# Regrouped probabilities with one run a partition, and inverse totals turned by TensorE

## What was changed

`turned` and `gathered` (with the lower part that lies in the same place) get the group of 32 columns, or of 32 rows, as their first free dimension, ahead of the key tiles. One of the sixteen transfers then reads and writes one run of 6 x 128 floats in each of its 32 partitions, where it read and wrote six runs of 128 floats. The transposition writes, the rounding and the subtraction read, and TensorE's lower sum reads, through patterns with one more dimension; `probs_t_hi` keeps its layout. The sums, still guarded by 1e-9 on VectorE, are transposed by TensorE (128 x 4 to 4 x 128, in the PSUM bank of the queries), the reciprocal is taken from there a few slots later than before, and the transfer to DRAM writes four rows of 128 floats in place of 512 single elements.

```diff
--- before.py
+++ after.py
@@ -88,7 +88,6 @@
     KEY_PARTS = [(0, TKEYS), (TKEYS, TKEYS), (2 * TKEYS, P), (2 * TKEYS + P, P)]
     POOL_BANKS, KEY_BANKS, VALUE_BANKS = [0, 1, 6, 2], [3, 4, 5, 6], [7, 7, 4, 7]
     TILES = B * SB
-    KEY_BLOCKS = KEYS // BLK
     GROUPS = P // BLK
     PARTS = 3
     PART_TILES = KT // PARTS
@@ -136,7 +135,6 @@
     row_mean = put("row_mean", [P, P // R], F32)
     neg_max = put("neg_max", [P, SUB], F32)
     total = put("total", [P, 2 * SUB], F32)
-    inverse = put("inverse", [P, 2 * SUB], F32)
     max_parts = put("max_parts", [P, 2], F32)
     x_out = [put(f"x_out{n}", [P, TOK], F32) for n in range(2)]
 
@@ -168,12 +166,13 @@
     turned, gathered, probs_t_lo = [[], []], [[], []], [[], []]
     for b in range(B):
         for n in range(2):
-            turned[b].append(put(f"turned{b}_{n}", [P, KEY_BLOCKS, P], F32,
+            turned[b].append(put(f"turned{b}_{n}", [P, GROUPS, KT, P], F32,
                                  turned_at[b] + n * CHUNK_BYTES))
         for n in range(3):
             at = gathered_at[b] + n * CHUNK_BYTES
-            gathered[b].append(put(f"gathered{b}_{n}", [P, KT, TOK], F32, at))
-            probs_t_lo[b].append(put(f"probs_t_lo{b}_{n}", [P, KT, TOK], F32R, at))
+            gathered[b].append(put(f"gathered{b}_{n}", [P, GROUPS, KT, P], F32, at))
+            probs_t_lo[b].append(put(f"probs_t_lo{b}_{n}", [P, GROUPS, KT, P], F32R, at))
+    inverse = [put(f"inverse{n}", [SUB, P], F32) for n in range(2)]
     q_second_rows = put("q_second_rows", [P, TOK], F32, gathered_at[0] + CHUNK_BYTES)
     put_keys(0, gathered_at[1] + CHUNK_BYTES)
     pooled_t = put("pooled_t", [P, KEYS], F32)
@@ -238,6 +237,7 @@
     piece1_ps = banks(4, TOK).rearrange("p (a b) -> p a b", a=2)
     pool1_ps = banks(4, TKEYS)
     q_ps = banks(5, TOK)
+    total_ps = q_ps[0:SUB, 0:P]
     x1_ps = [banks(7, TOK), banks(6, TOK)]
 
     def part_of(bank, n):
@@ -310,6 +310,7 @@
     max_ready = sem("max_ready")
     exp_done = sem("exp_done")
     total_guarded = sem("total_guarded")
+    total_turned = sem("total_turned")
     inverse_ready = sem("inverse_ready")
     turned_made = sem("turned_made")
     regrouped = [sem(f"regrouped{n}") for n in range(2)]
@@ -356,6 +357,14 @@
 
         return slice(i * PART_TILES, (i + 1) * PART_TILES)
 
+    def flat(x):
+
+        return x.rearrange("p k t -> p (k t)")
+
+    def upper_part(c, i):
+
+        return probs_t_hi[c % 2][:, part_tiles(i), :].rearrange("p k (a t) -> p a k t", a=GROUPS)
+
     def by_tile(x, order):
 
         if order == "groups":
@@ -428,20 +437,19 @@
                     sp.wait_ge(values_summed, c - 2)
                 if c == CB + 1:
                     sp.wait_ge(piece_made, 4)
-                src = turned[b][n][:, :, :].rearrange("p (k f) t -> p k f t", f=GROUPS)
                 for a in range(GROUPS):
                     for f in range(GROUPS):
                         sp.dma_start(
-                            gathered[b][c % 3][f * BLK:(f + 1) * BLK, :, a * P:(a + 1) * P],
-                            src[a * BLK:(a + 1) * BLK, :, f, :]).then_inc(regrouped[n], 16)
+                            flat(gathered[b][c % 3][f * BLK:(f + 1) * BLK, a]),
+                            flat(turned[b][n][a * BLK:(a + 1) * BLK, f])
+                        ).then_inc(regrouped[n], 16)
 
             def save_inverse(c):
 
                 n = c % 2
                 sp.wait_ge(inverse_ready, c + 1)
-                sp.dma_start(inverse_dram[c].rearrange("(j p) -> p j", p=P),
-                             inverse[:, n * SUB:(n + 1) * SUB],
-                             allow_slow_non_contiguous=True).then_inc(inverse_saved[n], 16)
+                sp.dma_start(inverse_dram[c].rearrange("(j p) -> j p", p=P),
+                             inverse[n][:, :]).then_inc(inverse_saved[n], 16)
 
             def save_x1(c):
                 sp.wait_ge(x1_ready, c + 1)
@@ -554,8 +562,9 @@
 
                 b, t = c // CB, part_tiles(i)
                 pool.wait_ge(probs_hi_ready, c * PARTS + i + 1)
-                nc.gpsimd.tensor_tensor(probs_t_lo[b][c % 3][:, t, :], gathered[b][c % 3][:, t, :],
-                                        probs_t_hi[c % 2][:, t, :].bitcast(F32),
+                nc.gpsimd.tensor_tensor(probs_t_lo[b][c % 3][:, :, t, :],
+                                        gathered[b][c % 3][:, :, t, :],
+                                        upper_part(c, i).bitcast(F32),
                                         ALU.subtract).then_inc(probs_lo_ready, 1)
 
             def unscale_piece(m):
@@ -718,7 +727,7 @@
                         else:
                             pe.wait_ge(probs_lo_ready, c * PARTS + i + 1)
                     last = nc.tensor.matmul(x1_ps[c % 2], v_hi[b][:, t, :],
-                                            probs_t_lo[b][c % 3][:, t, :],
+                                            probs_t_lo[b][c % 3][:, :, t, :],
                                             start=False, stop=t == KT - 1)
                 if t == KT - 1:
                     last.then_inc(values_summed, 1)
@@ -738,10 +747,19 @@
                     last = nc.tensor.transpose(dst[:, w], rows[:, w], ident[:, :])
                 last.then_inc(q_transposed, 1)
 
+            def turn_totals(c):
+
+                pe.wait_ge(total_guarded, c + 1)
+                pe.wait_ge(q_lo_ready, min(c + 3, CHUNKS))
+                nc.tensor.transpose(total_ps, total[:, c % 2 * SUB:(c % 2 + 1) * SUB],
+                                    ident[:, :]).then_inc(total_turned, 1)
+
             def next_queries(c):
 
                 pe.wait_ge(q_loaded, 16 * (c - 1))
                 pe.wait_ge(q_lo_ready, c)
+                if c >= 3:
+                    pe.wait_ge(inverse_ready, c - 2)
                 transpose_queries(c, q_blocks, q_ps)
 
             def project_keys(n):
@@ -851,10 +869,14 @@
                         pe.wait_ge(w_split, WEIGHT_PIECES)
                     pe.wait_ge(exp_done, TILES - 1 + i)
                     up1(i, i, 0)
+                    if i == 1:
+                        turn_totals(CHUNKS - 1)
                 if s >= VALUES_SLOT:
                     sum_values(*divmod(s - VALUES_SLOT, SUB))
                 if s % SUB == 2 and s // SUB + 2 < CHUNKS:
                     next_queries(s // SUB + 2)
+                if s % SUB == 1 and s > SUB:
+                    turn_totals(s // SUB - 1)
                 t, m = divmod(s - POOL_SLOT, POOL_GAP)
                 if 0 <= t < HT and m < POOL_SLOTS:
                     pool_late_rows(t * POOL_SLOTS + m)
@@ -863,6 +885,7 @@
             sum_values(CHUNKS - 3, PARTS)
             for i in range(PARTS):
                 sum_upper(CHUNKS - 2, i)
+            pe.wait_ge(inverse_ready, CHUNKS)
             up1(2, 2, 0)
             sum_lower(CHUNKS - 2, range(KT))
             for i in range(PARTS):
@@ -961,7 +984,7 @@
                 if s >= 2:
                     act.wait_ge(turned_made, s - 1)
                 if s % SUB == 0 and c >= 2:
-                    act.wait_ge(inverse_ready, c - 1)
+                    act.wait_ge(total_turned, c - 1)
                 j = c % 2 * SUB + s % SUB
                 nc.scalar.activation(probs[s % 2][:, :], scores[s % 2], ACT.Exp,
                                      bias=neg_max[:, s % SUB:s % SUB + 1],
@@ -974,7 +997,7 @@
                     act.wait_ge(regrouped[c % 2], REGROUPED * (c // 2 + 1))
                     if c >= 2:
                         act.wait_ge(values_summed, c - 1)
-                nc.scalar.activation(probs_t_hi[c % 2][:, t, :], gathered[b][c % 3][:, t, :],
+                nc.scalar.activation(upper_part(c, i), gathered[b][c % 3][:, :, t, :],
                                      ACT.Copy).then_inc(probs_hi_ready, 1)
 
             def store_x1(c):
@@ -1185,21 +1208,26 @@
                     dve.wait_ge(part_copied, HT)
                 if j == 0 and c >= 2:
                     dve.wait_ge(regrouped[c % 2], REGROUPED * (c // 2))
+                dst = turned[c // CB][c % 2][:, :, :, j * BLK:(j + 1) * BLK]
                 nc.vector.transpose(
-                    turned[c // CB][c % 2][:, :, j * BLK:(j + 1) * BLK].bitcast(U32),
-                    probs[s % 2][:, :].bitcast(U32).rearrange("p (k t) -> p k t", t=BLK)
+                    dst.rearrange("p f k t -> p k f t").bitcast(U32),
+                    probs[s % 2][:, :].bitcast(U32).rearrange("p (k f t) -> p k f t",
+                                                              f=GROUPS, t=BLK)
                 ).then_inc(turned_made, 1)
 
-            def invert_totals(c):
+            def guard_totals(c):
 
                 cols = slice(c % 2 * SUB, (c % 2 + 1) * SUB)
                 dve.wait_ge(exp_done, (c + 1) * SUB)
                 nc.vector.tensor_scalar(total[:, cols], total[:, cols], 1e-9, None,
                                         ALU.add).then_inc(total_guarded, 1)
+
+            def invert_totals(c):
+
```

(15 more changed lines are left out.)

## What the kernel has to compute

```python
kv_pool = kv.reshape(B, H // r, r, W // r, r, C).mean(axis=(2, 4))
k = v = kv_pool.reshape(B, -1, C) @ w_sr
s = (1.0 / np.sqrt(C)) * (q @ k.transpose(0, 2, 1))
a = np.exp(s - s.max(-1, keepdims=True))
a /= a.sum(-1, keepdims=True) + 1e-09
x = (a @ v).reshape(B * N, C)           # 24576 tokens of 128
h = x @ w1_in;  x = (h * np.cos(h)) @ w1_out            # 128 -> 2048 -> 128
h = x @ w2_in;  y = (h * sigmoid(1.702 * h)) @ w2_out   # 128 -> 2048 -> 128
```

## Where the time went without the edit

| what | value |
|---|---|
| time, median of 3 (lowest, highest) | 2986.73 us (2985.21, 2989.27) |
| profiled execution: time, span | 2993.62 us, 2991.9 us |
| busy share of the span: PE, PEld, DVE, ACT, POOL | 90%, 74%, 69%, 64%, 71% |
| chain that ended last, whole span | PE 71%, SPq 17%, DMA 7% |
| chain that ended last, 500 to 800 us | SPq L434 63.1%, DMA gathered<-turned 18.4%, DVE turned L1188 2.5% |
| last upper sums of the attention stage begin | 892.86 us |
| 700 to 800 us: busy us of PE, DVE, ACT, POOL; clock; DMA share | 63.40, 47.60, 48.74, 48.56; 0.90; 0.88 |
| 600 to 700 us: the same | 62.20, 42.98, 43.40, 43.87; 0.78; 0.89 |
| 1500 to 1600 us: the same | 100.00, 79.15, 73.12, 85.59; 1.00; 0.10 |

### Profiler output for the unedited kernel

One profiled execution on the slowest core, in us unless ns is written; L12 is line 12 of the kernel. 1 busy time (PEld: TensorE's weight loads), 2 busy tenths in 40 slices (PEclk: granted clock), 3 DMA queues, 4 the chain that ended last, 5 costly groups with the idle time before them and its releaser, 6 DMA issues.

```text
span 2991.9 us, 37632 instructions
## 1 busy us (share of the span) xinstructions
PE 2678.8 (90%) x11749; PEld 2200.4 (74%) x11749; DVE 2072.8 (69%) x2264; ACT 1918.6 (64%) x2278; POOL 2125.0 (71%) x1784
## 2 busy tenths in 40 slices
PE   7677757665659999999999999999999999999999
PEld 5466546454447888888888888888888888888887
DVE  6344445444448777788787777878777787777776
ACT  3344435443448777777777777777777777777776
POOL 1344335443449888888888888888888888888884
PEclk9778778877879999999999999999999999999999
DMA  6898998989880000000000000000000000000000
GB/s 173 136 153 126 138 120 117 135 130 125 115 121 19 22 21 11 21 21 11 21 21 21 11 21 21 12 20 21 21 11 21 21 16 15 21 21 11 21 15 11
DMA packets 336681, 156.14 MB, mean 52 GB/s; under 512 B 142448, under 2 KB 314608, under 8 KB 335600
## 3 DMA queue, kind: packets, MB, share of 16 engines
q1 hardware_dynamic: 335568, 155.30, 31.3%
q10 hardware_dynamic: 1056, 0.13, 0.0%
HBM read 54.59 MB, written 25.26 MB: 27 GB/s over the span
## 4 chain that ended last, share of the span: by engine, by line
PE 71%; SPq 17%; DMA 7%; DVE 2%; issue 2%; POOL 1%; ACT 1%; DVEq 0%; POOLq 0%
PE psum L633 23%; PE psum L635 23%; PE psum L634 23%; SPq L434 15%; DMA gathered<-turned 4%; DMA q_blocks<-in_q 2%; POOL g_lo L618 1%; DVE neg_max L1177 1%; DVE turned L1188 1%; SPq L442 0%; PE psum L705 0%; SPq L448 0%; ACT probs_t_hi L977 0%; SPq L420 0%; PE psum L707 0%
## 5 line engine op out<-in xcount | busy, mean ns | idle before, releaser
L618 POOL TENSOR_TENSOR g_lo<-g,g_hi 128x512 fp32r<-128x512 f32 x768 | 1132.0, 1474 | 65.6 <-ACT g_hi L1092 5.5
L1303 DVE TENSOR_TENSOR g_lo<-g,g_hi 128x1024 fp32r<-128x1024 f32 (+1 forms) x396 | 643.9, 1627 | 436.9 <-ACT g L1087 435.1
L1085 ACT ACTIVATE g_hi<-psum 128x1024 fp32r<-128x1024 f32 (+1 forms) x396 | 397.3, 1003 | 559.5 <-PE psum L635 559.5
L615 POOL CAST g_hi<-g 128x512 fp32r<-128x512 f32 x750 | 553.1, 737 | 238.3 <-DVE g L1294 238.3
L557 POOL TENSOR_TENSOR probs_t_lo<-gathered,probs_t_hi 128x1024 fp32r<-128x1024 f32 x140 | 332.1, 2386 | 470.6 <-ACT probs_t_hi L977 470.6
L633 PE MATMUL psum<-g_hi,w_lo 128*128 128x512 f32 x1536 | 597.9, 389 | 0.8 <-POOL g_lo L618 0.8
L633 PE MATMUL psum<-x_hi,w_lo 128*128 128x512 f32 x1536 | 598.5, 390 | 0.0
L634 PE MATMUL psum<-x_lo,w_hi 128*128 128x512 f32 x1536 | 598.1, 389 | 0.0
L635 PE MATMUL psum<-x_hi,w_hi 128*128 128x512 f32 x1536 | 598.1, 389 | 0.0
L634 PE MATMUL psum<-g_lo,w_hi 128*128 128x512 f32 x1536 | 597.5, 389 | 0.0
L635 PE MATMUL psum<-g_hi,w_hi 128*128 128x512 f32 x1536 | 597.5, 389 | 0.0
(11 more groups left out here) (82 smaller groups left out, 2985.0 us busy)
## 6 DMA issues: line engine op xcount, KB each, us to landing
gathered<-turned SPq DMA_DIRECT2D x768, 96.0 KB, 5.1
x_dram<-x_out SPq DMA_DIRECT2D x48, 256.0 KB, 11.5
x_raw<-x_dram SPq DMA_DIRECT2D x48, 256.0 KB, 2.7
x_inv<-inverse_dram SPq DMA_DIRECT2D x48, 256.0 KB, 3.3
out<-y_blocks SPq DMA_DIRECT2D x190, 64.0 KB, 2.7
q_blocks<-in_q SPq DMA_DIRECT2D x47, 256.0 KB, 11.5
kv_all<-in_kv SPq DMA_DIRECT2D x6, 1024.0 KB, 9.8
kv_all<-in_kv SPq DMA_DIRECT2D x12, 512.0 KB, 13.1
```

The source lines that it names most:

```text
L615: nc.gpsimd.tensor_copy(g1_hi[at][:, t], g1[at][:, t]).then_inc(g1_hi_ready, 1)
L618: nc.gpsimd.tensor_tensor(g1_lo[at][:, t], g1[at][:, t], g1_hi[at][:, t].bitcast(F32), ALU.subtract).then_inc(g1_lo_ready, 1)
L1085: nc.scalar.activation(g2_hi[ring2(j, p)][:, t], h2[buffer2(j)][:, t], ACT.Silu, scale=GELU)
L1303: nc.vector.tensor_tensor(g2_lo[ring2(j, p)][:, t], g2[ring2(j, p)][:, t], g2_hi[ring2(j, p)][:, t].bitcast(F32), ALU.subtract).then_inc(g ...
```

## A guess before measuring

Attention was taken as bound by the regrouping and its queue, the networks by TensorE. A chunk goes from 18.2 to 12.9 us, 240 us over 46 chunks, less about 5: 2750 us, range 2690 to 2820.

## On the chip

Run time went down by 8.8%.

The kernel after takes 2723.35 us (median of 8 runs, 2721.25 to 2724.71) against 2985.40 us for the kernel before (median of 8, 2982.97 to 2989.27): ratio 0.9122, 95% interval 0.9112 to 0.9131. The whole difference lies in the attention stage and the handover from it to the networks.

The account below looks back on a forecast made before the run.

Parts of the forecast that it names:

- The issuing queue is held back by the transfer engines: Attention stage: sixteen regrouping transfers hold the issuing queue 16.4 and 14.7 us a chunk, though an undisturbed issue takes 0.607 us.
- About 4,700 packets a chunk fall to about 1,600, and that frees the transfer engines: Attention stage: 3,068 of about 4,700 packets a chunk fall away, so the transfer engines should cease to be the bound.
- The queue's 12.1 us of issues are the limit that remains, with the engines' loop close to it: Attention stage after the change: issues of about 12.1 us and a two-tile loop of 11.3 to 12.3 us a chunk remain.
- The engines' loop: Attention stage: score product, maximum, exponential and its sum, rounding, upper sum and semaphores over two tiles, 11.3 to 12.3 us a chunk.
- The sum: Attention stage: 18.2 to 12.9 us a chunk, 5.3 us over 46 chunks, 240 us, less about 5 us.
- the margin of 0.8 us above the queue's 12.1: Attention stage: the forecast period was 12.9 us a chunk for queue and engines' loop together, above the queue's 12.1 us.
- TensorE's granted clock rises as its stalls end: Attention stage: TensorE's granted clock, 0.78 to 0.90, should rise; the sum already counts its work at the full clock.
- A transfer with one run a partition is served by a few engines and lands later: Rival for the attention stage: it stays as long or gets longer, about 3,010 us; chance of slower 0.03.
- 5 us for the added transposes and later inverses: Attention stage: a cost of about 5 us, taken off the forecast gain of 240 us.

## Review

### Why the prediction was right in its time and wrong about the share of each part

**The main cause.** The inverse of the sums, 2 KB a chunk, was written to DRAM as 512 single floats. With this write alone turned into 128 runs of four floats the kernel took 2752.57 us against 2986.83 (234 us less); with the transposed inverse alone, four rows of 128 floats, 2739.52 against 2967.68 (228 us less); with the new layout of the regrouping alone, 2907.96 against 2967.68 (60 us less). The whole change took 262 us off. The 60 us of the layout are not added to the 228: with the writes gone, what the layout still brings is about 16 us (2739.52 against 2723.35). These two times are of two series of runs, in which the kernel before differs by 18 us. The two profiled spans differ by 11.6 us; the ratios to before, 0.9242 and 0.9122, would make it 36 us.

**The issuing queue is held back by the transfer engines: right.** Before, a chunk's sixteen issues took 14.9 us at the median of the timeline between 200 and 600 us, with single ones up to 10.4 us; after, 10.1 us, and the longest single one from 300 to 600 us took 2.02 us. Of the chain that ended last in 500 to 800 us before, the regrouping issues made 63.1%.

**About 4,700 packets a chunk fall to about 1,600, and that frees the transfer engines: the step that failed.** The prediction gave all 3,068 packets that fall away the same part in this. By such a count, 2,560 of them, and with them most of the gain, belong to the new layout. Transfer engine time a chunk, from the busy share in 300 to 600 us times 16 engines times the mean period of the whole stage, says otherwise:

| kernel | share | period, us | engine us a chunk |
|---|---|---|---|
| before | 0.91 | 17.49 | 255 |
| inverse part alone | 0.66 | 12.39 | 131 |
| layout alone | 0.85 | 15.73 | 214 |
| inverse as runs of four | 0.65 | 12.70 | 132 |
| after | 0.68 | 12.14 | 132 |

508 packets fewer took away 124 engine us, or 7.7 us of all sixteen engines a chunk. With these writes gone, the further 2,560 packets, which made runs of 3,072 bytes from runs of 512, took away nothing; with the writes in place they took away 41 engine us (255 to 214).

The four-byte packets do not hold the engines themselves. In the trace's record of each packet, 300 to 600 us, they take 9 ns at the median and fill 3% of the engines' time. The others are held up: a 512-byte packet of the kernel before takes 62 ns in the mean, and 31 ns with the transposed inverse alone; packets that last over 1 us number 640 before, and 8 then. Of the 124 engine us some 6 are in the four-byte packets, the rest in packets beside and behind them. What holds these up is not shown.

With the new layout alone this goes on: 586 packets last over 1 us. The Trainium skill (DMA: Bandwidth & Descriptors, Specifications) gives 512 bytes as the least transfer for line rate, with a read-modify-write below it. The first half agrees with the runs: 131 engine us a chunk with runs of 512 bytes, 132 with 3,072. No run shows the second, and a size under 512 bytes does not by itself explain the cost, because 128 writes of 16 bytes landed in 1.7 us. The Trainium skill (DMA: Bandwidth & Descriptors, Rules for kernel authors) also says that a strided or non-contiguous last dimension becomes one descriptor for each element; the trace agrees, with some 530 packets of four bytes more a chunk before than with four rows.

The figure that should have warned was at hand. In the kernel before, a 2 KB transfer takes 11.1 us to land and the 256 KB transfers behind it take 11 to 12 us, where the networks' stage loads as much in 2.7 us. That does not fit packets of one price. Nor does a mean of 128 GB/s that is made of stretches at 245 GB/s and stretches at 10 to 70.

**Why the layout alone still gave 60 us.** With the slow writes in place, a chunk's sixteen issues took 10.4 us at the median, against 14.9 us before, but the regrouping transfers still landed in 6.8 us at the median. Part of the limit moved from the issues to the landings: from 200 to 600 us the queue stood still for 65 us, against 21 us before, and of the chain that ended last in 300 to 600 us the issues made 39.6% and the landings 23.7%. The queue seems to be held back by the number of packets that wait behind the slow writes; no run tested that by itself.

**The queue's 12.1 us of issues are the limit that remains, with the engines' loop close to it: right in the first half.** The period after is 12.14 us. Four further issues a chunk, with the same bytes, made it 14.53 us and the kernel 2843.48 us, 120 us slower than after, in another series of runs. Of the chain that ended last in 300 to 600 us after, the regrouping issues made 65.9%. The engines' loop, put at 11.3 to 12.3 us, does not set the period: had it done so, four issues could not have added their full 2.39 us. How close it comes was not measured, and two terms of that loop, 1.04 us for the scores and 0.92 us for the upper sum, stand in no row shown.

**The sum: two terms off by the same amount, which is luck.** It went from 18.2 to 12.9 us, 5.3 us over 46 chunks, 240 us rounded, less 5. The mean period before is 17.49 us, because 18.2 was read from one chunk, and the one after is 12.14 us, because the margin of 0.8 us above the queue's 12.1 was not needed. The difference is 5.35 us, over 47.75 periods 255.6 us. The 12.5 us at the handover to the networks were not in the sum; there TensorE waits 18.9 us for the last upper parts in the 50 us behind the last exponential before, and 7.8 us after. So 235 us were forecast, and the medians are 262 us apart. Luck also hid the wrong share of each part: the change does both, and once the engines are free the queue is the limit, whichever part freed them. For the new layout alone the same count of packets would have missed, since it took 2907.96 us.

**TensorE's granted clock rises as its stalls end: right.** From 40 us to the end of the scores it is 0.81 of full speed before and 0.97 after. It is hardly a cause of its own: before and after the change the queue is the limit, and TensorE is busy for 471.7 of 564 us after. This is argued from the slack; no run held the clock fixed.

**A transfer with one run a partition is served by a few engines and lands later: it did not land later.** These transfers land in 2.2 us at the median, with runs of 512 bytes as with runs of 3,072, once the single-float writes are gone.

**5 us for the added transposes and later inverses: not visible.** VectorE's part got dearer (the reciprocal 928 ns, where it took 178), but VectorE is not the limit. With only the write's form changed, and no transposition by TensorE, the kernel takes 2752.6 us; with the transposition and four rows, 2739.5 us (on another chip, where the kernel before was 19 us faster too). By the ratios to before, 0.9210 (0.9180 to 0.9241) and 0.9242 (0.9209 to 0.9275), the two can't be told apart.

### What to carry to other kernels

Price a transfer by its own landing time and by the bandwidth in narrow slices behind its issue, not by its bytes or a mean cost of a packet: 2 KB a chunk written as 512 single floats cost this kernel some 230 us in 48 chunks. With that write mended, joining the 512-byte runs of 75 MB of regrouping to longer ones brought some 16 us, or 36 us by the ratios. Before data is laid out anew, look whether the small side transfer on the same engines can become short contiguous runs; here the other order of the indices in one write got nine tenths of the gain, though a kernel that uses it also needs a read in the same order, which was not measured. When the transfer engines are free again, count the issues of the queue, which at about 0.6 us each are the next limit.

### What was not expected of the hardware

- The 512 single-float writes to DRAM, 2 KB a chunk, cost 124 us of transfer engine time a chunk (7.7 us of all sixteen), though a four-byte packet takes 9 ns at the median. The time lies in other packets: 640 of them lasted over 1 us in 300 us, 8 without the writes, and 256 KB landed in 11.6 us, and in 2.1 us without them.
- Once those writes were gone, runs of 3,072 bytes between SBUF partitions were no better than runs of 512 bytes: 132 and 131 engine us a chunk, landing in 2.2 us both. Sixteen issues took 10.1 us at the median in place of 10.35, which at 0.25 us a chunk is 12 us over the kernel.
- The reciprocal of the same 512 numbers takes 928 ns on VectorE as 4 x 128 read from PSUM, where it took 178 ns as 128 x 4 in SBUF:

```profile
L1230 DVE RECIPROCAL inverse<-psum 4x128 f32<-4x128 f32 x25 | 23.2, 928 | 5.2 <-PE psum L754 5.0
```

How much of this is the shape or the source is not shown. The guard in front of it, 128 x 4 in SBUF in both kernels, went from 127 to 790 ns at the median when only its place in the order of instructions changed (300 to 600 us).
